# Attention with values in two equal groups of queries and the values behind the scores

## The chip, the cores and the metric

The kernel runs on one core of a Trainium2 chip. The metric is device time in microseconds (us): 649.14 us is the median of three runs (648.46 to 650.12). PE is TensorE, DVE VectorE, ACT ScalarE, POOL GpSimd; SP issues the DMAs.

## The reference

Sixteen attention heads (batch 2, 8 heads) of 1152 keys and values, 64 deep, with the queries averaged in pairs, so 576 queries a head; then two feed-forward layers on the 1152 rows of 512 that come out.

```python
q_pool = q.reshape(B, H, S // 2, 2, D).mean(axis=3)
scores = scale * np.matmul(q_pool, k.transpose(0, 1, 3, 2))
scores = scores - np.max(scores, axis=-1, keepdims=True)
attn = np.exp(scores)
attn = attn / (np.sum(attn, axis=-1, keepdims=True) + 1e-09)
x = np.matmul(attn, v)                    # to rows of H * D = 512
h = x @ w_in;  x = np.maximum(0.01 * h, h) @ w_out
h = x @ w_in2; out = (h * np.tanh(softplus(h))) @ w_out2
```

## The kernel before

All of it is ordered by hand: each engine has its own program, and semaphores tie them together. The attention part treats the heads in 8 pairs. A pair has 2 x 576 = 1152 queries, nine tiles of 128; a tile passes through these stages:

- scores (line 686, PE): 12 matmuls over 64 rows each, two at a time on the two halves of the array, into four PSUM banks. There is one set of these banks, so the scores of a tile wait until the row maximum of the tile before has read them (`max_done`). Eight tiles belong to one head. One tile takes the last 64 queries of both heads and needs 24 matmuls; it stands at place 7 of the pair.
- row maximum (`row_max`, line 530, DVE), which also moves the scores to SBUF; exponential with row sum (`exp`, line 389, ACT); guard and reciprocal (lines 543 and 548, DVE); scaling (`normalise`, line 333, POOL).
- transposes (line 702, PE): 18 of 64x64-row pieces into three banks, four steps behind the scores (`LATE`).
- copies of these banks into `pT`: one on DVE (`copy_of_first`, line 538), two on ACT (`copy_of_last`, lines 397 and 399).
- values (line 721, PE): for each of nine blocks of 128 keys and each head one fp32 matmul with all queries of a group as columns, into bank 7. The page counts each as two instructions. DVE copies the sum out (`copy_of_values`, line 555), and ACT and POOL split it in a high and a low part for the layers (lines 404 and 327).

The queries of a head form a wide group of 384 (tiles 0 to 5 of the pair, two buffers) and a narrow one of 192 (tiles 6 to 8). The table `VALUES` says which blocks are multiplied at each step; with wide blocks there are steps of two blocks and steps of one, with narrow ones three in each of three steps. In a step PE runs the transposes of tile step - 4, then values, then the scores of tile step. ACT and DVE run their copies of tile step - 4 in the same step.

At the start the first pair's keys and queries are split into high and low parts by ACT, DVE and POOL (`first_k_hi`, `first_k_lo`, `first_pair_B`); keys of the second head (lines 379 and 521 in their second run, loaded at line 207) are needed from tile 3 on. In the loops these two stand in step 1, ACT's behind the exponential of tile 0 and DVE's behind the row maximum of tile 0; the row maximum of tile 1 comes behind DVE's.

Behind the last tile stand five steps (`LAST_VALUES`) with the rest of the transposes and values and the first three blocks of the layers (`up`, line 744). The layers (lines 744 and 773) are 2304 matmuls of 384 columns; their first down-projection waits for all values and for the split of the first hidden block.

Of the kernel before, what the change touches and what calls it, by code (L numbers as in the profile page):

```python
# [10 lines left out]
P = 128  # L11


def attention_two_mlps(nc, q, k, v, w, out):
# [10 lines left out]


    NPAIR, _, _, HK = k.shape
    S = 2 * HK
# [4 lines left out]
    PT = 9  # L33
# [6 lines left out]
    LATE = 4  # L40
    WIDE, NARROW = 384, 192
    DM = 512
# [13 lines left out]
    with ExitStack() as whole:  # L56
# [31 lines left out]
        x_sum = sb(attn, "x_sum", [P, 2, NQ])  # L88
        pT_wide = sb(attn, "pT_wide", [P, KT, 2, 2, WIDE])
        pT_narrow = sb(attn, "pT_narrow", [P, KT, 2, NARROW])  # L90
        attn.close()
# [34 lines left out]
        def score_banks():  # L126
            return ps[:, 0:4, 0:PIECE]

        def half_at(tile, h):

            pair, t = divmod(tile, PT)
            if t < 6:
                c = t % 3 * P + h * D
                return pT_wide[:, :, pair % 2, t // 3, c:c + D]
            if t == 7:
                return pT_narrow[:, :, h, P:P + D]
            return pT_narrow[:, :, (t - 6) // 2, h * D:h * D + D]

        def ninth_at(tile):

            pair, t = divmod(tile, PT)
            if t < 6:
                return pT_wide[:, KT - 1, pair % 2, t // 3, t % 3 * P:t % 3 * P + P]
            if t == 7:
                return pT_narrow[:, KT - 1, :, P:P + D]
            return pT_narrow[:, KT - 1, (t - 6) // 2, 0:P]

        def half_bank(h):
            return ps[:, 4 + h, :].rearrange("p (t n) -> p t n", t=KT - 1)

        def ninth_bank():
            return ps[:, 6, 0:P]

        def groups_over(tile):

            pair, t = divmod(tile, PT)
            return max(2 * pair - 3, 0) if t < 6 else 2 * pair

        def group(g):

            return g // 2, g % 2 * WIDE, (WIDE, NARROW)[g % 2]


        VALUES = [(1, 6, 9, 2), (0, 0, 2, 1), (0, 2, 3, 1), (0, 3, 5, 1), (0, 5, 6, 1), (0, 6, 8, 1), (0, 8, 9, 1),
                  (1, 0, 3, 1), (1, 3, 6, 1)]

        LAST_VALUES = [(1, 6, 9, 2), (0, 0, 3, 1), (0, 3, 6, 1), (0, 6, 9, 1), (1, 0, 9, 1)]
        STEPS = TILES + len(LAST_VALUES)

        def values_at(step):  # L170
            part, a, b, late = VALUES[step % PT] if step < TILES else LAST_VALUES[step - TILES]
            pair = min(step // PT, NPAIR) - late
            return (2 * pair + part, a, b) if pair >= 0 else None
# [200 lines left out]
        def _(act):  # L374
# [17 lines left out]
            def copy_of_last(tile):  # L392

                act.wait_ge(p_filled, tile + 1)
                if groups_over(tile):
                    act.wait_ge(pv_done, groups_over(tile))
                act.copy(half_at(tile, 1)[:, 0:KT - 1, :], half_bank(1)).then_inc(last_copied, 1)
                ninth = ninth_bank().rearrange("p (h n) -> p h n", h=2) if tile % PT == 7 else ninth_bank()
                act.copy(ninth_at(tile), ninth).then_inc(last_copied, 1)

# [24 lines left out]
            for step in range(STEPS):  # L425
                n, t = divmod(step, PT)
                if 0 <= step - LATE < TILES:
                    copy_of_last(step - LATE)
                if 0 <= step - 1 < TILES:
                    exp(step - 1)  # L430
                if step == 1:
                    first_k_hi(1)
                if t == 2 and n >= 2:
                    hi_of_x(n - 2)
                if n == NPAIR - 1 and t < 2 * FIRST_W and t % 2 == 0:
                    split_w_hi(t // 2)
                if TILES <= step < TILES + EARLY - FIRST_W:
                    split_w_hi(FIRST_W + step - TILES)
# [63 lines left out]
        def _(dve):  # L502
# [30 lines left out]
            def copy_of_first(tile):  # L533

                dve.wait_ge(p_filled, tile + 1)
                if groups_over(tile):
                    dve.wait_ge(pv_done, groups_over(tile))
                dve.tensor_copy(half_at(tile, 0)[:, 0:KT - 1, :], half_bank(0)).then_inc(first_copied, 1)  # L538

# [10 lines left out]
            def copy_of_values(g):  # L550
                n, first, width = group(g)
# [3 lines left out]
                dve.tensor_copy(x_sum[:, n % 2, first:first + width], ps[:, 7, 0:width]).then_inc(x_added, 1)  # L555

# [88 lines left out]
        def _(pe):  # L645
# [8 lines left out]
            def scores(tile):  # L654
# [4 lines left out]
                if t == 0:  # L659
# [13 lines left out]
                heads = []  # L673
                if t in (0, 1, 2, 6, 7):
                    heads.append((0, (t if t < 3 else t - 3) * P))
                if t in (3, 4, 5, 7, 8):
                    heads.append((1, NQ if t == 7 else NQ + GAP + D + (t - 3 if t < 6 else 3) * P))
                if tile >= 1:
# [28 lines left out]
            def values(g, a, b):  # L707

                n, _, width = group(g)
                if a == 0:  # L710
                    for hh in range(2):
                        pe.wait_ge(v_in[(2 * n + hh) % 4], 16 * (n // 2 + 1))
                    last_tile = PT * n + (5, 8)[g % 2]
                    pe.wait_ge(first_copied, last_tile + 1)
# [3 lines left out]
                for kt in range(a, b):  # L718
                    for hh in range(2):
                        moving = pT_narrow[:, kt, hh, :] if g % 2 else pT_wide[:, kt, n % 2, hh, :]  # L720
                        last = pe.matmul(ps[hh * D:hh * D + D, 7, 0:width], v_all[:, (2 * n + hh) % 4, kt, :], moving,  # L721
                                         start=(kt == 0), stop=(kt == KT - 1))
                if b == KT:
# [92 lines left out]
```

## Time and profile before

| | |
|---|---|
| runs, device time | 648.46, 649.14, 650.12 us (median 649.14) |
| the profiled execution: device time | 649.96 us |
| the profiled execution: span of the trace | 648.2 us |
| mean granted TensorE clock | 0.974 of full speed |
| PE busy | 624.3 us, 96% |
| DVE, ACT, POOL busy | 444.6, 318.3, 245.1 us |
| chain that ended last | PE 88%, DVE 6%, issue 4%, ACT 1% |

The span is the time from the first to the last instruction; 1.8 us of the device time lie outside it. A matmul's recorded end is modelled, so the start of the next group tells more than the end of the last. Engines other than PE count only while their own work runs. The granted clock is 1.0 at 2.4 GHz and 0.5 at 1.2 GHz.

### The profile page before, as it was taken

What the parts mean: (1) busy time and instruction counts of PE and PEld (TensorE: products, weight loads), DVE (VectorE), ACT (ScalarE), POOL (GpSimd) and SP (SyncE); (2) the same over time, 40 slices, a digit from 0 to 9 for tenths busy, and PEclk for the clock granted to TensorE, in tenths of its full rate; (3) what the DMA queues carried; (4) which work ended last, traced back from release to release, by engine and by line L of the source; (5) the groups of instructions that cost most, each with busy time, mean ns of one, the idle gap of its engine ahead of it and who ended that gap; (6) DMA issues with size and microseconds to landing.
All of it is one profiled execution on the core that took longest, in us unless ns stands there. A gap on an engine that the chain in (4) does not pass through costs nothing.

```text
span 648.2 us, 12863 instructions
## 1 busy us (share of the span) xinstructions
PE 624.3 (96%) x5172; PEld 568.5 (88%) x5172; DVE 444.6 (69%) x878; ACT 318.3 (49%) x595; POOL 245.1 (38%) x202
## 2 busy tenths in 40 slices
PE   5799999999999989999999999998999999999996
PEld 5777776776776769999999999998999999999996
DVE  4657878888787629633433356559988888888886
ACT  3557778777779733211211133346554544455442
POOL 4747778678778669600000017754100000000000
PEclk9569999999999999999999999999999999999999
DMA  5825344353333135300000003441000100001001
GB/s 160 266 75 141 86 143 112 89 149 96 111 75 104 33 98 163 133 30 2 2 1 0 1 4 126 131 130 33 1 1 2 49 1 1 2 1 50 1 1 50
DMA packets 16364, 42.97 MB, mean 66 GB/s; under 512 B 1840, under 2 KB 3376, under 8 KB 16304
## 3 DMA queue, kind: packets, MB, share of 16 engines
q1 hardware_dynamic: 16304, 42.15, 21.7%
q8 instruction: 41, 0.67, 0.5%
q14 instruction: 19, 0.16, 0.1%
HBM read 31.52 MB, written 2.36 MB: 52 GB/s over the span
## 4 chain that ended last, share of the span: by engine, by line
PE 88%; DVE 6%; issue 4%; ACT 1%; POOL 0%; POOLq 0%; ACTq 0%
PE ps L744 30%; PE ps L773 30%; PE ps L686 13%; PE ps L721 10%; PE ps L702 4%; DVE prob L530 3%; PE ps L650 1%; DVE numer L595 1%; DVE g_lo L601 0%; DVE numer L593 0%; DVE numer L614 0%; DVE expo L611 0%; DVE g_raw L617 0%; DVE g_lo L584 0%; ACT expo L454 0%
## 5 line engine op out<-in xcount | busy, mean ns | idle before, releaser
L773 PE MATMUL ps<-g_hi,w_st 128*128 128x384 f32 x768 | 212.2, 337 | 7.0 <-DVE x_lo L623 2.8
L744 PE MATMUL ps<-x_hi,w_st 128*128 128x384 f32 x768 | 213.1, 338 | 0.0
L773 PEld LDWEIGHTS ps<-g_hi,w_st 128*128 128x128 f32 x768 | 141.1, 189 | 8.5 <-issue 3.1
L339 POOL TENSOR_TENSOR w_st<-w_raw,w_st 128x512 fp32r<-128x512 f32 x64 | 89.2, 1418 | 142.1 <-ACT w_st L420 142.0
L744 PEld LDWEIGHTS ps<-x_hi,w_st 128*128 128x128 f32 x768 | 140.6, 188 | 1.5 <-issue 1.5
L744 PE MATMUL ps<-x_lo,w_st 128*128 128x384 f32 x384 | 129.9, 338 | 0.0
L530 DVE TENSOR_SCALAR_CACHE_REDUCE prob<-ps 128x1152 f32<-128x1152 f32 x72 | 97.7, 1357 | 46.0 <-PE ps L686 46.0
L773 PE MATMUL ps<-g_lo,w_st 128*128 128x384 f32 x384 | 129.1, 336 | 0.0
L686 PEld LDWEIGHTS ps<-k_st,q_st 64*128 64x128 f32 x960 | 71.7, 200 | 46.4 <-DVE prob L530 35.2
L333 POOL TENSOR_SCALAR prob<-prob,recip 128x1152 f32<-128x1152 f32 x72 | 88.8, 1234 | 52.0 <-DVE recip L548 51.7
L686 PE MATMUL ps<-k_st,q_st 64*128 64x288 f32 x960 | 89.5, 325 | 12.0 <-DVE prob L530 9.7
L389 ACT ACTIVATE prob<-prob,negmax 128x1152 f32<-128x1152 f32 x72 | 90.8, 1261 | 12.6 <-DVE prob L530 8.5
L447 ACT ACTIVATE g_raw<-ps 128x384 f32<-128x384 f32 x48 | 23.6, 491 | 137.8 <-PE ps L744 137.8
L578 DVE TENSOR_TENSOR g_raw<-ps,g_raw 128x384 f32<-128x384 f32 x48 | 26.7, 557 | 90.4 <-ACT g_raw L447 90.4
L773 PEld LDWEIGHTS ps<-g_lo,w_st 128*128 128x128 f32 x384 | 72.6, 189 | 0.0
L744 PEld LDWEIGHTS ps<-x_lo,w_st 128*128 128x128 f32 x384 | 72.1, 188 | 0.0
L721 PE MATMUL ps<-pT_wide,v_all 128*64 128x384 f32 x288 | 57.4, 510 | 0.0
L702 PEld LDWEIGHTS ps<-ident,prob 64*128 64x128 f32 x1296 | 54.0, 146 | 1.7 <-issue 1.6
L702 PE MATMUL ps<-ident,prob 64*128 64x64 f32 x1296 | 55.0, 230 | 0.4 <-DVE pT_wide L538 0.4
L454 ACT ACTIVATE expo<-ps 128x384 f32<-128x384 f32 x48 | 23.6, 492 | 63.5 <-PE ps L744 60.4
L584 DVE TENSOR_TENSOR g_lo<-g_raw,g_hi 128x384 fp32r<-128x384 f32 x48 | 49.6, 1033 | 1.6
L460 ACT ACTIVATE expo<-numer,two 128x384 f32<-128x384 f32 x48 | 29.7, 619 | 35.3 <-DVE numer L595 35.3
(55 smaller groups left out, 622.3 us busy)
## 6 DMA issues: line engine op xcount, KB each, us to landing
w_raw<-in_w_dram SPq DMA_DIRECT2D x32, 512.0 KB, 3.5
q_st<-q_raw SPq DMA_DIRECT2D x28, 288.0 KB, 4.9
k_raw<-in_k_dram SPq DMA_DIRECT2D x16, 288.0 KB, 3.1
v_all<-in_v_dram SPq DMA_DIRECT2D x16, 288.0 KB, 3.1
q_raw<-in_q_dram SPq DMA_DIRECT2D x7, 576.0 KB, 3.7
out_dram<-y_out SPq DMA_DIRECT2D x12, 192.0 KB, 2.0
q_raw<-in_q_dram SPq DMA_DIRECT2D x2, 288.0 KB, 4.2
q_first<-in_q_dram SPq DMA_DIRECT2D x2, 288.0 KB, 5.8
```

Of the source, the lines that this page charges most:

```text
L333: pool.tensor_scalar(p, p, recip[:, tile % NS:tile % NS + 1], 1.0, ALU.mult, ALU.mult)\
L339: pool.tensor_tensor(w_slot(1, u % NF, c.start, c.stop), w_raw[:, u % NR, c], w_slot(0, u % NF, c.start, c.stop).bitcast(F32), ALU.subtrac ...
L389: act.activation(p, p, ACT.Exp, bias=negmax[:, s], scale=-1.0, accum_out=rowsum[:, s])\
L460: act.activation(e, numer[:, m % 2, :], ACT.Ln, bias=two[:, :]).then_inc(log_done, 1)
L530: dve.tensor_scalar(prob[:, s, :].rearrange("p (c n) -> p c n", c=4), score_banks(), -QSCALE, None, ALU.mult, ALU.min, accum_out=negmax[:, ...
L578: dve.tensor_tensor(g, up_bank(u), g, ALU.max).then_inc(leaky_done, 1)
L584: dve.tensor_tensor(g_lo[:, u % NG, :], g, g_hi[:, u % NG, :].bitcast(F32), ALU.subtract)\
L686: last = pe.matmul(ps[:, 2 * half + piece, 0:PIECE], q_st[r, n % 2, a, col:col + P], k_st[r, n % 2, hh, b, c:c + PIECE], start=(i == 0), s ...
L702: last = pe.transpose(to, prob[r, tile % NS, kt * P:kt * P + P], ident[r, r])
L721: last = pe.matmul(ps[hh * D:hh * D + D, 7, 0:width], v_all[:, (2 * n + hh) % 4, kt, :], moving, start=(kt == 0), stop=(kt == KT - 1))
L744: last = pe.matmul(up_bank(u), w_slot(a, ft, kt * P, kt * P + P), (x_hi, x_lo)[b][:, kt, tokens(bk)], start=(kt == 0 and n == 0), stop=(kt ...
L773: last = pe.matmul(down_bank(dt), w_slot(a, ft, DM + dt * P, DM + dt * P + P), (g_hi, g_lo)[b][:, u % NG, :], start=(ft == 0 and n == 0), ...
```

## The change

- The groups are now two of 288 queries of each head. The 24-matmul tile moves from place 7 to place 4 of the pair and holds, for each head, the last 32 queries of both groups; on the host the queries are reordered to fit. Tiles 0 to 3 with the first half of tile 4's columns feed group 0, tiles 5 to 8 with the other half group 1.
- `pT` is one buffer for each group; before, the wide group had two and the narrow one one.
- `VALUES`: two blocks in seven of the nine steps, three in one, one in one. The first block of a pair's group 0 is multiplied in the last step of the pair itself, right after its copies.
- In a step PE now runs transposes, scores, values (before: transposes, values, scores).
- DVE's row maximum stands one loop step earlier, behind the copy, guard and reciprocal; `copy_of_values` then comes behind the row maximum. ACT's split of the second head's keys stands ahead of the exponential of tile 0. The second head's keys are needed from tile 2 on.
- Behind the last tile the values take 18 blocks of 288 (one of them in the last step with scores) where 12 blocks of 192 and 9 of 384 stood.

```diff
+        PLACE = {0: (0, 0, 0), 1: (0, 0, P), 2: (0, 1, 0), 3: (0, 1, P),
+                 5: (1, 0, 0), 6: (1, 0, P), 7: (1, 1, 0), 8: (1, 1, P)}
+        MIXED = 4
         def half_at(tile, h):
+            if tile % PT == MIXED:
+                return pT[:, 0:KT - 1, :, h, 2 * P:GQ]
+            g, head, c = PLACE[tile % PT]
+            return pT[:, 0:KT - 1, g, head, c + h * D:c + h * D + D]
...
+        def half_from(tile, h):
+            return half_bank(h).rearrange("p t (g n) -> p t g n", g=2) if tile % PT == MIXED else half_bank(h)
...
         def groups_over(tile):
             pair, t = divmod(tile, PT)
-            return max(2 * pair - 3, 0) if t < 6 else 2 * pair
+            return max(2 * pair - 1, 0) if t < MIXED else 2 * pair
...
-        VALUES = [(1, 6, 9, 2), (0, 0, 2, 1), (0, 2, 3, 1), (0, 3, 5, 1), (0, 5, 6, 1), (0, 6, 8, 1), (0, 8, 9, 1),
-                  (1, 0, 3, 1), (1, 3, 6, 1)]
-        LAST_VALUES = [(1, 6, 9, 2), (0, 0, 3, 1), (0, 3, 6, 1), (0, 6, 9, 1), (1, 0, 9, 1)]
+        VALUES = [(0, 1, 3, 1), (0, 3, 5, 1), (0, 5, 7, 1), (0, 7, 9, 1), (1, 0, 2, 1), (1, 2, 4, 1), (1, 4, 6, 1),
+                  (1, 6, 9, 1), (0, 0, 1, 0)]
+        LAST_VALUES = [(0, 1, 4, 1), (0, 4, 7, 1), (0, 7, 9, 1), None, (1, 0, 9, 1)]
...
                     exp(step - 1)
-                if step == 1:
+                if step == 0:
                     first_k_hi(1)
...
             for step in range(STEPS):
-                if 0 <= step - 1 < TILES:
-                    row_max(step - 1)
-                if step == 1:
-                    first_k_lo(1)
                 if 0 <= step - LATE < TILES:
                     copy_of_first(step - LATE)
                 if 0 <= step - 2 < TILES:
                     guard_sum(step - 2)
                     reciprocal(step - 2)
+                if step < TILES:
+                    row_max(step)
+                if step == 0:
+                    first_k_lo(1)
                 if group_ended(step) is not None:
                     copy_of_values(group_ended(step))
...
-                if t == 3:
+                if t == 2:
                     if n == 0:
                         pe.wait_ge(k_first_lo, 2)
                         pe.wait_ge(qB_lo, 1)
...
                 if 0 <= step - LATE < TILES:
                     transpose(step - LATE)
-                if step == STEPS - 1:
-                    up(LAG - 1)
+                if step < TILES:
+                    scores(step)
+                if step >= STEPS - LAG:
+                    up(step - STEPS + LAG)
                 if values_at(step) is not None:
                     values(*values_at(step))
-                if step < TILES:
-                    scores(step)
-                if STEPS - LAG <= step < STEPS - 1:
-                    up(step - STEPS + LAG)
...
+    q = q[:, :, :, _np.r_[0:256, 288:544, 256:288, 544:576]]
```

## Rows read from the trace of the kernel before

**Rows 1.** Busy time by stretch: stretch, length, then busy us and count by engine, PEclk.

```profile
140.00:170.00 30.00, 29.67 (x428) 22.37 (x426) 24.31 (x58) 23.33 (x45) 21.41 (x19) 1.00 0.42 119
...
300.00:400.00 100.00, 100.00 (x574) 100.00 (x572) 43.59 (x80) 18.90 (x35) 11.26 (x8) 1.00 0.05 16
```

**Rows 2.** Timeline of a pair in full swing: start, length, engine, line, operation [idle before].

```profile
153.15 1.36 DVE L530 TENSOR_SCALAR_CACHE_REDUCE prob<-ps 128x1152 f32<-128x1152 f32 x1 [0.76 <-PE ps L686]
...
154.57 0.83 PEld L686 LDWEIGHTS ps<-k_st,q_st 64*128 64x128 f32 x12 [0.78 <-DVE prob L530]
...
155.47 0.72 PE L702 MATMUL ps<-ident,prob 64*128 64x64 f32 x18
...
155.67 1.36 DVE L530 TENSOR_SCALAR_CACHE_REDUCE prob<-ps 128x1152 f32<-128x1152 f32 x1 [0.30 <-PE ps L686]
...
156.11 1.51 PE L721 MATMUL ps<-pT_wide,v_all 128*64 128x384 f32 x8
...
157.55 1.06 PE L686 MATMUL ps<-k_st,q_st 64*128 64x288 f32 x12
...
162.76 1.86 PE L686 MATMUL ps<-k_st,q_st 64*128 64x288 f32 x24
...
166.23 1.06 PE L686 MATMUL ps<-k_st,q_st 64*128 64x288 f32 x12
```

**Rows 3.** Timeline of the first tiles, 7 to 16 us.

```profile
7.33 0.57 ACT L384 CAST q_st<-q_sum 128x448 fp32r<-128x448 f32 x1 [0.23 <-DVE q_sum L511]
...
10.94 1.06 PE L686 MATMUL ps<-k_st,q_st 64*128 64x288 f32 x12 [1.56 <-DVE prob L530]
...
12.08 0.66 ACT L379 CAST k_st<-k_raw 128x576 fp32r<-128x576 f32 x1
12.09 1.40 POOL L290 TENSOR_TENSOR q_st<-q_first,q_st 128x576 fp32r<-128x576 f32 x1
12.77 1.34 DVE L521 TENSOR_TENSOR k_st<-k_raw,k_st 128x576 fp32r<-128x576 f32 x1 [1.98 <-ACT k_st L379]
13.45 1.91 POOL L297 TENSOR_TENSOR q_sum<-q_raw 128x576 f32<-128x576 f32 x1
...
15.44 1.81 PE L686 MATMUL ps<-k_st,q_st 64*128 64x288 f32 x12 [3.44 <-DVE prob L530]
```

**Rows 4.** The load at line 207 (second half of the keys).

```profile
L207 SPq DMA_DIRECT2D k_raw<-in_k_dram x1: 585/585/585, 2.4 to 2.4; - x1
...
DMA to landing us min/median/max: 4.8/4.8/4.8
```

**Rows 5.** Timeline, PE alone, end of the first pair.

```profile
31.88 3.25 PE L686 MATMUL ps<-k_st,q_st 64*128 64x288 f32 x24 [0.50 <-DVE prob L530]
...
39.95 1.81 PE L686 MATMUL ps<-k_st,q_st 64*128 64x288 f32 x12 [0.60 <-DVE prob L530]
...
42.65 2.50 PE L721 MATMUL ps<-pT_wide,v_all 128*64 128x384 f32 x8
...
45.08 1.07 PE L686 MATMUL ps<-k_st,q_st 64*128 64x288 f32 x12
```

**Rows 6.** Busy time in short stretches where the granted clock changes (columns as in 1).

```profile
13.00:14.00 1.00, 0.00 (x0) 0.00 (x0) 1.00 (x1) 0.00 (x0) 1.00 (x2) 0.98 0.00 0
...
44.50:45.00 0.50, 0.50 (x4) 0.00 (x0) 0.00 (x0) 0.26 (x2) 0.50 (x1) 0.82 0.00 0
...
242.00:244.00 2.00, 1.15 (x4) 1.16 (x5) 1.97 (x3) 1.89 (x4) 2.00 (x3) 0.66 0.00 0
```

**Rows 7.** Timeline, PE alone, behind the last scores.

```profile
216.97 1.06 PE L686 MATMUL ps<-k_st,q_st 64*128 64x288 f32 x12
...
220.14 0.78 PE L702 MATMUL ps<-ident,prob 64*128 64x64 f32 x18 [0.43 <-DVE pT_wide L538]
...
222.94 0.78 PE L702 MATMUL ps<-ident,prob 64*128 64x64 f32 x18
...
223.65 2.16 PE L721 MATMUL ps<-pT_wide,v_all 128*64 128x384 f32 x12
```

More of the change, by code:

```diff
@@ L40, in attention_two_mlps @@
     LATE = 4
-    WIDE, NARROW = 384, 192
+    GQ = NQ // 2
+    TAIL = GQ - 2 * P
     DM = 512
@@ L127, in score_banks @@
             return ps[:, 0:4, 0:PIECE]
+        PLACE = {0: (0, 0, 0), 1: (0, 0, P), 2: (0, 1, 0), 3: (0, 1, P),
+                 5: (1, 0, 0), 6: (1, 0, P), 7: (1, 1, 0), 8: (1, 1, P)}
+        MIXED = 4
         def half_at(tile, h):
[L131 to L137, printed above, removed]
@@ L139, in ninth_at @@
-        def ninth_at(tile):
[L141 to L146, printed above, removed]
+            if tile % PT == MIXED:
+                return pT[:, 0:KT - 1, :, h, 2 * P:GQ]
+            g, head, c = PLACE[tile % PT]
+            return pT[:, 0:KT - 1, g, head, c + h * D:c + h * D + D]
@@ L148, in half_bank, with ninth_from @@
+        def ninth_at(tile):
+            if tile % PT == MIXED:
+                return pT[:, KT - 1, :, :, 2 * P:GQ]
+            g, head, c = PLACE[tile % PT]
+            return pT[:, KT - 1, g, head, c:c + P]
         def half_bank(h):
             return ps[:, 4 + h, :].rearrange("p (t n) -> p t n", t=KT - 1)
+        def half_from(tile, h):
+            return half_bank(h).rearrange("p t (g n) -> p t g n", g=2) if tile % PT == MIXED else half_bank(h)
         def ninth_bank():
             return ps[:, 6, 0:P]
+        def ninth_from(tile):
+            return ninth_bank().rearrange("p (h g n) -> p g h n", h=2, g=2) if tile % PT == MIXED else ninth_bank()
@@ L168, in attention_two_mlps @@
+        VALUES = [(0, 1, 3, 1), (0, 3, 5, 1), (0, 5, 7, 1), (0, 7, 9, 1), (1, 0, 2, 1), (1, 2, 4, 1), (1, 4, 6, 1),
+                  (1, 6, 9, 1), (0, 0, 1, 0)]
+        LAST_VALUES = [(0, 1, 4, 1), (0, 4, 7, 1), (0, 7, 9, 1), None, (1, 0, 9, 1)]
         STEPS = TILES + len(LAST_VALUES)
         def values_at(step):
-            part, a, b, late = VALUES[step % PT] if step < TILES else LAST_VALUES[step - TILES]
+            now = VALUES[step % PT] if step < TILES else LAST_VALUES[step - TILES]
+            if now is None:
+                return None
+            part, a, b, late = now
@@ L396, in copy_of_last @@
                     act.wait_ge(pv_done, groups_over(tile))
-                act.copy(half_at(tile, 1)[:, 0:KT - 1, :], half_bank(1)).then_inc(last_copied, 1)
-                ninth = ninth_bank().rearrange("p (h n) -> p h n", h=2) if tile % PT == 7 else ninth_bank()
-                act.copy(ninth_at(tile), ninth).then_inc(last_copied, 1)
+                act.copy(half_at(tile, 1), half_from(tile, 1)).then_inc(last_copied, 1)
+                act.copy(ninth_at(tile), ninth_from(tile)).then_inc(last_copied, 1)
             def hi_of_x(n):
@@ L537, in copy_of_first @@
                     dve.wait_ge(pv_done, groups_over(tile))
-                dve.tensor_copy(half_at(tile, 0)[:, 0:KT - 1, :], half_bank(0)).then_inc(first_copied, 1)
+                dve.tensor_copy(half_at(tile, 0), half_from(tile, 0)).then_inc(first_copied, 1)
             def guard_sum(tile):
@@ L550, in copy_of_values @@
             def copy_of_values(g):
-                n, first, width = group(g)
+                n, queries = group(g)
                 dve.wait_ge(pv_done, g + 1)
@@ L554, in copy_of_values @@
                     dve.wait_ge(x_lo_done, n - 1)
-                dve.tensor_copy(x_sum[:, n % 2, first:first + width], ps[:, 7, 0:width]).then_inc(x_added, 1)
+                dve.tensor_copy(x_sum[:, n % 2, queries], ps[:, 7, 0:GQ]).then_inc(x_added, 1)
             first_k_lo(0)
@@ L672, in scores @@
                         pe.wait_ge(k_split, 4 * n)
[L673 to L677, printed above, removed]
+                if t == MIXED:
+                    heads = [(0, 4 * P), (1, NQ)]
+                else:
+                    part, hh, c = PLACE[t]
+                    heads = [(hh, hh * (NQ + GAP + D) + part * 2 * P + c)]
                 if tile >= 1:
@@ L707, in values @@
             def values(g, a, b):
-                n, _, width = group(g)
+                n, _ = group(g)
                 if a == 0:
@@ L719, in values @@
                     for hh in range(2):
-                        moving = pT_narrow[:, kt, hh, :] if g % 2 else pT_wide[:, kt, n % 2, hh, :]
-                        last = pe.matmul(ps[hh * D:hh * D + D, 7, 0:width], v_all[:, (2 * n + hh) % 4, kt, :], moving,
-                                         start=(kt == 0), stop=(kt == KT - 1))
+                        last = pe.matmul(ps[hh * D:hh * D + D, 7, 0:GQ], v_all[:, (2 * n + hh) % 4, kt, :],
+                                         pT[:, kt, g % 2, hh, :], start=(kt == 0), stop=(kt == KT - 1))
                 if b == KT:
```

8 lines of the change are left out of this document (4 added, 4 removed).

## The prediction

> **What bounds the kernel now.** I read the busy time by stretch first, then the timeline of one pair in full swing, then the stretches in which the granted clock is not 1.0, and last the ends of the attention part. From 300 us on PE is busy without a gap [rows 1]: the layers are bound by matmuls that the change does not touch, so what it is worth lies before some 245 us. In the attention part PE is also busy 29.67 of 30 us [rows 1], but that hides two different steps, which the timeline shows [rows 2].
>
> In a step with one wide block the scores at 154.57 start right after the row maximum that began at 153.15 and took 1.36 (it ends at 154.51). Scores to row maximum take 1.10 (154.57 to 155.67), row maximum to the next scores 1.42: a ring of 2.53 that no step can beat, since there is one set of score banks. In a step with two wide blocks PE itself is the limit: scores to transposes 0.90, transposes to values 0.64, values to scores 1.44, together 2.98; the row maximum (155.67 to 157.03) is done half a microsecond before the scores at 157.55.
>
> At both ends there is more to see. The third tile's scores start at 15.44 after PE waited 3.44 [rows 3]. In that wait the clock falls: the mean of 0.98 over 13 to 14 us puts it at 13.96. It comes back at 44.68 (0.82 over half a microsecond) [rows 6], so 31 us run at 1.2 GHz.
>
> **Part 1: the ring.** A wide block costs 0.65 (values of three blocks are recorded with 2.16, of two with 1.51 [rows 2, 7]), so a call costs 0.14 beyond its blocks. Taken in proportion to the columns, a block of 288 costs 0.49: two 1.12, three 1.61, one 0.63. The columns of a pair are the same, 9 x (384 + 192) = 18 x 288. The 24 matmuls cost 0.81 more than 12 (3.47 from 162.76 to 166.23, less 0.64, less three narrow blocks at 1.12, against 0.90 [rows 2]).
>
> What is new is the order scores, values, transposes. With the old passages a step of two blocks would be 0.90 + 0.64 + 1.12 = 2.66. But in the old order one passage is cheaper than the rest. Values begin 0.08 before the recorded end of the transposes (0.72 and 0.64), scores 0.07 before that of the values (1.51 and 1.44); only the transposes begin 0.16 before the end of the scores (1.06 and 0.90) [rows 2]. That passage is gone. Scores to values by the common measure cost 1.06 - 0.08 = 0.98, and transposes behind values take 0.71 (222.94 to 223.65 [rows 7]), not 0.64. If nothing comes in their place a step is 0.98 + 1.12 + 0.71 = 2.81; if scores overlap with the transposes ahead of them as the reverse did, 2.66. I take 2.70, near the lower end, because scores and transposes both load 64x128 pieces in the rows, but the transposes are short and may hide less.
>
> The Trainium skill (TensorEngine Tiling, Key Properties) says that changing the tiling mode drains the engine, and changing only the tile does not. The rows agree for three passages and for the exception, 0.08 against 0.16. By that rule the new order has as many changes of mode as the old one, and a step would cost 2.66.
>
> Call the step r. From the scores of tile 10 (45.08 [rows 5]) to those of tile 71 (216.97 [rows 7]) there are 61 steps, 171.89 now. Afterwards 55 of them cost r, seven of these 0.81 more (24 matmuls) and seven 0.49 more (three blocks), and six with one block are bound by the row maximum at 2.53: 55r + 24.28. With r = 2.70 this is 172.8, **0.9 longer**; with 2.66 it is 1.3 shorter, with 2.81 it is 6.9 longer. The balance removes the one-block waits (three a pair, about 0.2 each), and the order takes it back.
>
> What I count at nothing here, and its cover: `copy_of_values` behind the row maximum holds up DVE's next copy and row maximum only if the values end after it; scores to the end of two blocks is 0.98 + 1.12 = 2.10, before the row maximum's end at 2.47. With three blocks it waits some 0.15, while transposes still run. The copies of a step go on as soon as the transposes end, with the scores on PE, where DVE waits 0.30 to 0.76 now [rows 2]. The copies of tile 4 with runs of 32 and the first block behind them lie in the one-block step, which has 0.3 to spare; past that they would cost 0.1 for each 0.1. The single buffer of `pT` is overwritten four steps after its last block; the transposes stand between. The keys for place 2 are split by place 7 of the pair before.
>
> **Part 2: the start.** ACT is free at 7.90 (7.33 + 0.57 [rows 3]); the second head's keys were issued at 2.4 and landed 4.8 later, about 7.2 [rows 4]. Yet their split runs at 12.08, behind the exponential, DVE's at 12.77 with 1.34, and the row maximum of tile 1 only behind that [rows 3]. Now ACT splits at 7.9, DVE at 10.8 behind the row maximum of tile 0, until 12.1. The row maximum of tile 1 then starts with the end of its scores (10.94 + 1.10) and ends near 13.5. Tile 2 is now of the second head and waits for POOL's last part too: 12.09 + 1.40 = 13.49 [rows 3]. One of POOL's operations took 1.91 beside DVE's split, so up to 14.0. I take 13.8 for the third scores, **1.6 earlier**.
>
> From there the steps of the first pair are set by the row maximum at the low clock: (31.88 - 15.44)/5 = 3.29, and 4.78 with 24 matmuls (39.95 - 31.88 - 3.29 [rows 3, 5]). Tile 8 starts at 13.8 + 5 x 3.29 + 4.78 = 35.0. From here on values fill PE, two steps sooner than now. Scores and transposes take 2.70 at the low clock (39.95 to 42.65), one block about 2 x 0.49 + 0.14 = 1.12: tile 9 starts at 38.85. The clock came back 4.7 after PE had lost its gaps (39.95 to 44.68 [rows 5, 6]); the same lag puts it at 39.8, inside tile 9's scores. The rest of them 0.3, values 1.12, transposes 0.71: tile 10 at 42.0, **3.1 before** 45.08. With a return at 44.7 as now it would be 0.9, with one at 38.5 about 3.8.
>
> **Part 3: the end.** Behind the last scores stand 12 narrow and 9 wide blocks, 12 x 0.325 + 9 x 0.65 = 9.75; afterwards 18 of 288, 8.78. The wait of 0.43 of transposes on DVE's copy [rows 7] goes, as three blocks of values now lie between. Against it the two dearer passages, 0.15, and I allow 0.2 for the values that wait on tile 4's copies and for the wider last copy ahead of the layers: **1.1 shorter**.
>
> **Sum.** Against the profiled execution's 649.96: -3.1 + 0.9 - 1.1 = -3.3, so 646.7. That execution was 0.8 above the median of the runs shown, 649.14, so I predict 645.8. What counts as no change is 0.3%, 1.95 us.
>
> **The rivals.**
>
> *Slower: scores behind transposes overlap nothing.* Then r = 2.81, the 61 steps take 6.9 longer, and the time is 649.14 - 3.1 + 6.9 - 1.1 = 651.8. The sign turns at 55r + 24.28 = 171.89 + 4.2, r = 2.76. For it: every other passage in the rows waits until 0.08 before the end. Against it: the one that does not joins the same two groups. Chance 14%, with all r above 2.76.
>
> *The clock.* PE's wait ahead of tile 2 shrinks from 3.44 to 1.8. A wait of 1.56 (ahead of the scores at 10.94) left the clock alone, and it fell 1.96 into the long one [rows 3, 6]. If it holds, tile 10 comes after six steps of 2.53, one of 3.34 and one of 2.70 from 13.8, at 35.0: 10.1 earlier, and the time is 638.8. If it falls and comes back in tile 4's step, where 24 matmuls and transposes run without a gap, tile 5 starts at 25.2, tile 10 at 38.0, and the time is 641.8. Against both: with scores alone PE works only 1.06 of 2.53 until the transposes begin. 24% together, half of it each.
>
> The Trainium skill (TensorE: Matmul & The Clock Gate, Why this matters for your kernels) blames long idle gaps between bursts for the fall. By that rule the shorter wait would leave the clock high and 638.8 is the time; the trace agrees in so far as the fall came in the longest wait.
>
> *The clock comes back no sooner than now.* Then the start gives 0.9, and -0.9 + 0.9 - 1.1 leaves 648.0, no change. It came back in a stretch with values of wide blocks; half as many columns at tile 8 may not do. 12%.
>
> **How the numbers follow.** The forecast has 50%; its own range, r from 2.66 to 2.74 and the start from 2.4 to 3.8, is 643 to 647.5. The range 638.5 to 649.0 takes in the clock and the unchanged case and leaves out most of the slower one and a little below, under 2 in 10. Faster by over 0.3% (below 647.2): 44 of the forecast's 50, 24 of the clock, 3 of the late return, 71%. Slower by over 0.3% needs r above 2.80: 9%. The rest, 20%, is the same.
>
> **What would show it.** Scores of tile 2 near 13.8 and of tile 10 near 42; a pair in full swing of 25.4 with eight steps bound by PE and one by the row maximum; values 0.9 to 1.0 behind the scores; no wait of transposes on copies at the end. Scores that wait on the row maximum in most steps, or a step above 2.76, would prove the ring wrong, and a granted clock of 1.0 before 35 us the start.

## The result and the profile after

| | before | after |
|---|---|---|
| device time, median of 7 runs each | 649.94 us (647.94 to 650.45) | 645.54 us (644.50 to 647.45) |
| the profiled execution: device time | 649.96 us | 645.54 us |
| its span, mean granted clock | 648.2 us, 0.974 | 643.7 us, 0.984 |

The ratio is 0.9942 (95% interval 0.9926 to 0.9959): faster by 0.6%, and within 0.3 us of the forecast of 645.8. Whether the parts of the sum are right as well has to be read from five stretches, parted by four starts on PE: scores of tile 10, scores of tile 71, the last block of the layers that runs among the values (`up`), the first down-projection.

The first stretch, timeline of the kernel after (start, length, engine, line, operation, [idle before and its releaser]):

```profile
8.62 0.67 ACT L388 CAST k_st<-k_raw 128x576 fp32r<-128x576 f32 x1
10.85 0.76 DVE L529 TENSOR_TENSOR k_st<-k_raw,k_st 128x576 fp32r<-128x576 f32 x1
11.01 1.86 POOL L295 TENSOR_TENSOR q_first<-q_first 128x576 f32<-128x576 f32 x1 [9.54 <-DMA q_first<-in_q_dram]
...
13.72 1.41 POOL L299 TENSOR_TENSOR q_st<-q_first,q_st 128x576 fp32r<-128x576 f32 x1
15.23 1.81 PE L694 MATMUL ps<-k_st,q_st 64*128 64x288 f32 x12 [3.09 <-POOL q_st L299]
21.77 3.25 PE L694 MATMUL ps<-k_st,q_st 64*128 64x288 f32 x24 [0.50 <-DVE prob L538]
...
39.38 1.05 PE L694 MATMUL ps<-k_st,q_st 64*128 64x288 f32 x12
```

Against [rows 3, 5]: the split of the second head's keys did move, from 12.08 to 8.62 on ACT and from 12.77 to 10.85 on DVE. But the scores of tile 2 start at 15.23, hardly before the old 15.44. What they wait for is a new releaser: POOL's preparation of the second head's queries, which began only at 11.01, when its load had landed, and then took 1.86 + 0.67 + 1.41. Tile 10, all the same, starts at 39.38 instead of 45.08. The busy time in short stretches tells why (stretch, length, then busy us and count of PE, PEld, DVE, ACT, POOL, then PEclk):

```profile
12.00:13.00 1.00, 0.14 (x3) 0.00 (x0) 0.82 (x1) 0.32 (x2) 0.91 (x2) 0.92 0.47 53
...
26.00:26.50 0.50, 0.02 (x2) 0.02 (x2) 0.50 (x3) 0.47 (x1) 0.00 (x0) 0.50 0.98 230
26.50:27.00 0.50, 0.50 (x8) 0.50 (x10) 0.50 (x2) 0.50 (x3) 0.00 (x0) 1.00 0.42 97
...
442.00:443.00 1.00, 0.00 (x0) 0.00 (x0) 1.00 (x3) 1.00 (x4) 1.00 (x1) 0.96 0.00 0
443.00:444.00 1.00, 0.91 (x3) 0.94 (x4) 1.00 (x3) 1.00 (x4) 1.00 (x2) 0.50 0.00 0
446.00:447.00 1.00, 1.00 (x6) 1.00 (x6) 0.93 (x3) 1.00 (x2) 0.00 (x0) 0.83 0.00 0
```

The clock fell in PE's wait, at 12.84 (0.92 over 12 to 13), and was back at about 26.5, at the end of tile 4's step. Before, it fell at 13.96 and came back at 44.68 [rows 6]: at the start 31 us of low clock have become 13.7. Both executions also have a low stretch of some 3.4 us about the first down-projection (from 242.7 before [rows 6], from 238.1 after), which cancels in the difference.

The last three lines are a loss that no part of the change explains: at the change from the first layer to the second PE waits 2.83 us, and in this execution the clock fell at the end of that wait, at 442.9, and stayed low for some 3.4 us. Before, the wait is as long, and the clock stays at 1.00:

```profile
448.00:449.00 1.00, 0.00 (x0) 0.01 (x1) 1.00 (x3) 1.00 (x4) 1.00 (x1) 1.00 0.00 0
449.00:450.00 1.00, 0.98 (x6) 1.00 (x7) 1.00 (x3) 1.00 (x3) 1.00 (x2) 1.00 0.00 0
...
449.02 0.41 PE L773 MATMUL ps<-g_hi,w_st 128*128 128x384 f32 x1 [2.83 <-DVE x_lo L623]
```

It belongs to neither kernel: of the thirteen profiled executions of this document, all with a wait of 2.83 to 2.85 there, the clock fell in nine (three of five with the old groups, six of eight with the new ones).

The steady state, PE and the row maximum in a pair of the kernel after, with a two-block step ahead and the one-block step and its neighbour behind:

```profile
143.13 0.78 PE L710 MATMUL ps<-ident,prob 64*128 64x64 f32 x18
143.71 1.05 PE L694 MATMUL ps<-k_st,q_st 64*128 64x288 f32 x12
144.70 1.19 PE L728 MATMUL ps<-pT,v_all 128*64 128x288 f32 x8
144.84 1.36 DVE L538 TENSOR_SCALAR_CACHE_REDUCE prob<-ps 128x1152 f32<-128x1152 f32 x1
145.82 0.78 PE L710 MATMUL ps<-ident,prob 64*128 64x64 f32 x18
146.40 1.05 PE L694 MATMUL ps<-k_st,q_st 64*128 64x288 f32 x12
...
161.10 1.04 PE L694 MATMUL ps<-k_st,q_st 64*128 64x288 f32 x12
162.24 1.36 DVE L538 TENSOR_SCALAR_CACHE_REDUCE prob<-ps 128x1152 f32<-128x1152 f32 x1
162.36 0.71 PE L728 MATMUL ps<-pT,v_all 128*64 128x288 f32 x4 [0.21 <-ACT pT L407]
163.75 1.05 PE L694 MATMUL ps<-k_st,q_st 64*128 64x288 f32 x12
166.44 1.05 PE L694 MATMUL ps<-k_st,q_st 64*128 64x288 f32 x12
```

Read against [rows 2]: the new passages are 0.99 (scores to values, 143.71 to 144.70), 1.12 (values to transposes) and 0.58 (transposes to scores), and the step is 2.69. The row maximum ends 0.2 before the scores at 146.40, so PE sets this step. In the one-block step the row maximum is still the last to end, at 163.60 (162.24 + 1.36), and the next scores start 0.15 behind it: 2.65, more than the 2.53 of before.

The end, PE in the kernel after:

```profile
211.92 1.04 PE L694 MATMUL ps<-k_st,q_st 64*128 64x288 f32 x12
...
232.20 0.44 PE L751 MATMUL ps<-x_hi,w_st 128*128 128x384 f32 x1
...
236.80 0.44 PE L778 MATMUL ps<-g_hi,w_st 128*128 128x384 f32 x1 [2.22 <-DVE g_lo L592]
```

and in the kernel before, the same `up` and the same first down-projection:

```profile
238.34 0.44 PE L744 MATMUL ps<-x_hi,w_st 128*128 128x384 f32 x1
...
242.85 0.69 PE L773 MATMUL ps<-g_hi,w_st 128*128 128x384 f32 x1 [2.13 <-DVE g_lo L584]
```

No transposes wait on DVE's copy any more. The five stretches side by side (us; before and after each in its profiled execution):

| stretch | before | after | difference | predicted |
|---|---|---|---|---|
| start to scores of tile 10 | 45.08 | 39.38 | -5.70 | -3.1 |
| tile 10 to tile 71, 61 steps | 171.89 | 172.54 | +0.65 | +0.9 |
| tile 71 to the last `up` among the values | 21.37 | 20.28 | -1.09 | -1.1 |
| from there to the first down-projection | 4.51 | 4.60 | +0.09 | 0 |
| the layers to the end | 405.35 | 406.90 | +1.55 | 0 |
| sum: the span | 648.2 | 643.7 | -4.5 | -3.3 |

The old end is 238.34 less 216.97 [rows 7].

### The profile page after: what moved, and what is told of

Read it like the earlier page. It is cut to its first block, busy times and chain, and to the rows that moved or that the text cites. A ratio compares the mean times of both kernels' runs of the same rounds, so it can differ in the third digit from the quotient of the medians.

```text
span 643.7 us, 12875 instructions
## 1 busy us (share of the span) xinstructions
PE 620.1 (96%) x5172; PEld 559.3 (87%) x5172; DVE 442.2 (69%) x878; ACT 313.0 (49%) x595; POOL 245.5 (38%) x202
## 4 chain that ended last, share of the span: by engine, by line
PE 92%; DVE 4%; DMA 1%; issue 1%; ACT 1%; POOL 1%; SPq 0%; ACTq 0%; POOLq 0%
PE ps L751 31%; PE ps L778 30%; PE ps L728 12%; PE ps L694 11%; PE ps L710 7%; DVE prob L538 1%; DMA q_first<-in_q_dram 1%; DVE numer L603 1%; DVE g_lo L609 0%; DVE numer L601 0%; POOL q_first L295 0%; DVE numer L622 0%; DVE expo L619 0%; DVE g_raw L625 0%; DVE g_lo L592 0%
## 5 line engine op out<-in xcount | busy, mean ns | idle before, releaser
L694 PE MATMUL ps<-k_st,q_st 64*128 64x288 f32 x960 | 85.0, 312 | 10.7 <-DVE prob L538 7.0
L728 PE MATMUL ps<-pT,v_all 128*64 128x288 f32 x576 | 84.9, 418 | 1.4 <-ACT pT L407 1.4
L694 PEld LDWEIGHTS ps<-k_st,q_st 64*128 64x128 f32 x960 | 69.7, 193 | 13.1 <-DVE prob L538 6.3
L710 PEld LDWEIGHTS ps<-ident,prob 64*128 64x128 f32 x1296 | 47.4, 141 | 29.4 <-issue 23.2
L406 ACT COPY pT<-ps 128x512 f32<-128x512 f32 x72 | 42.3, 587 | 54.3 <-PE ps L710 53.5
L546 DVE COPY pT<-ps 128x512 f32<-128x512 f32 x72 | 49.8, 691 | 25.4 <-PE ps L710 24.9
L728 PEld LDWEIGHTS ps<-pT,v_all 128*64 128x64 f32 x576 | 35.5, 136 | 28.0 <-issue 12.8
L710 PE MATMUL ps<-ident,prob 64*128 64x64 f32 x1296 | 56.6, 230 | 0.0
```

Of the source, the lines that this page charges most:

```text
L406: act.copy(half_at(tile, 1), half_from(tile, 1)).then_inc(last_copied, 1)
L546: dve.tensor_copy(half_at(tile, 0), half_from(tile, 0)).then_inc(first_copied, 1)
L694: last = pe.matmul(ps[:, 2 * half + piece, 0:PIECE], q_st[r, n % 2, a, col:col + P], k_st[r, n % 2, hh, b, c:c + PIECE], start=(i == 0), s ...
L710: last = pe.transpose(to, prob[r, tile % NS, kt * P:kt * P + P], ident[r, r])
L728: last = pe.matmul(ps[hh * D:hh * D + D, 7, 0:GQ], v_all[:, (2 * n + hh) % 4, kt, :], pT[:, kt, g % 2, hh, :], start=(kt == 0), stop=(kt = ...
```

## The experiments

The theory after the first reading: the ring and the end are worth what was predicted, some -0.4 together, and nearly all of the gain is the start, the part of it above 2 us being the clock that comes back sooner. The rival: the new order and the equal groups are worth something that one profiled execution hides. Ratios are to the kernel before, run beside it on the same chip; its median was 648.2 to 649.9 from one set of runs to the next, so kernels of different sets are compared by their ratios. Five of the kernels add multiplications whose results nobody reads.

**The change once more**, unaltered.

> The changed kernel once more, for its start alone. In the profile the keys and queries of the second head landed at 10.9 us, 1.1 later than before, and the third tile's scores began at 15.2 instead of 13.8. If that is chance of the transfers, they land at another time here and the scores begin between 13.8 and 15.3; if the change makes them late, again at 15.2. The step of a pair is 2.69 either way. The clock comes back in tile 4's step (24 matmuls) again if its length there suffices, near 26 us; if that was chance, it returns near 40 in this run.

645.40 us, span 643.6. Tile 2 at 15.34, the clock back at about 26.2, tile 10 at 39.48: the early return is there in both profiled executions of the change. The load landed late here too (POOL began at 11.20). Over all profiled executions of this document POOL began between 9.84 and 11.20, at 11.04 in one kernel with the old groups and at 10.14 in the change with the clock held (both below), so nothing shows that the change makes it late.

**The one line alone.** In the kernel before, only ACT's split of the second head's keys moves ahead of the exponential:

```diff
-                if step == 1:
+                if step == 0:
                     first_k_hi(1)
```

> The kernel before, with ACT's split of the second head's keys ahead of the first exponential and nothing else. Theory that the start is worth its own time: the third tile's scores begin near 13.5 instead of 15.4, all that follows shifts by 1.9, and the time is 647.5 to 648.5. Rival, that the return of the clock decides and not the start: the clock still returns where values begin to fill TensorE, and the time falls by under 0.7. A third way: the shorter wait keeps the clock at 2.4 GHz and the time falls by 8 or more.

645.93 us (10 runs), 0.9952 (0.9934 to 0.9970). That is the whole gain of the change within the intervals, from one line, and more than the theory gave it. The 61 steps are the old ones, 171.90 (43.17 to 215.07). Tile 2:

```profile
13.71 1.81 PE L686 MATMUL ps<-k_st,q_st 64*128 64x288 f32 x12 [2.05 <-DVE prob L530]
```

With the old order of tiles, tile 2 belongs to the first head, needs nothing of POOL and starts as soon as the row maximum allows: 13.71, the time that the prediction gave for the change itself (13.8). The profiled execution was the longest of the ten (648.03), with the clock back at about 42.4; it is 2.0 shorter than before in its span, as the theory had it. The other nine were shorter by 0.3 to 3.3, with mean clocks of 0.976 to 0.981 against 0.974; no trace shows where theirs came back.

**The new groups in the old order**: transposes, values, scores; DVE's old order; the table one step later, as then the copies need.

```diff
-                if step < TILES:
-                    scores(step)
...
                 if values_at(step) is not None:
                     values(*values_at(step))
+                if step < TILES:
+                    scores(step)
```

> The changed kernel with the two equal groups, but the old order: transposes, values, scores, the table of blocks one step later, and DVE's row maximum where it was. Theory that the new order costs time in the ring: a step is 0.90 + 0.64 + 1.12 = 2.66 instead of 2.69, the step with one block 2.53 instead of 2.65, the 61 steps 170.6 instead of 172.5, and the time is 1.5 to 2 below the changed kernel's. Rival, that values behind the scores are what hides the row maximum: TensorE waits on the row maximum in the steps of two blocks, the 61 steps are over 172.5, and the time is that of the changed kernel or above.

647.06 us (12 runs, 643.77 to 649.53), 0.9970 (0.9947 to 0.9992). The two-block step is 2.67 (144.92 to 147.59), but once a pair this happens:

```profile
163.28 1.68 PE L728 MATMUL ps<-pT,v_all 128*64 128x288 f32 x12
164.89 1.06 PE L694 MATMUL ps<-k_st,q_st 64*128 64x288 f32 x12
165.06 0.59 ACT L406 COPY pT<-ps 128x512 f32<-128x512 f32 x1 [2.14 <-PE ps L728]
165.07 0.69 DVE L546 COPY pT<-ps 128x512 f32<-128x512 f32 x1 [0.87 <-PE ps L728]
167.80 1.06 PE L694 MATMUL ps<-k_st,q_st 64*128 64x288 f32 x12 [0.42 <-DVE prob L538]
```

Both copies into the group's only buffer wait for the last values that read it, the row maximum stands behind DVE's copy, and the scores wait for it: a step of 2.91. The pair takes 25.55 (142.25 to 167.80), no better than 25.36 before (140.87 to 166.23) and 25.41 after (141.03 to 166.44). The 61 steps take 173.33, not the 170.6 of the theory, and the time is not below the change's. So the new order does not make steps shorter; it is what lets one buffer do without that wait. (The old order with the new groups and two buffers was not tried.)

**The new order alone**, DVE's row maximum behind the copies included, with the old groups, buffers and table:

```diff
                 if 0 <= step - LATE < TILES:
                     transpose(step - LATE)
...
+                if step < TILES:
+                    scores(step)
...
                 if values_at(step) is not None:
                     values(*values_at(step))
-                if step < TILES:
-                    scores(step)
...
```

> The kernel before with the new order alone (transposes, scores, values; DVE's row maximum behind the copies), groups, buffers and table unchanged. By the passages measured in the changed kernel (0.98 scores to values, 0.59 transposes to scores) a step of two wide blocks is 3.01 instead of 2.98, of three narrow 2.69 instead of 2.67, of one wide block 2.53 to 2.65 instead of 2.53; the 61 steps take 172.3 to 174 instead of 171.9, and the time is that of the kernel before or up to 2 above. Rival, that the order is what helps: the 61 steps are below 171.5 and the time falls by 1 or more.

651.63 us (5 runs), 1.0039 (1.0027 to 1.0052), some 2.5 slower.

```profile
147.28 1.05 PE L686 MATMUL ps<-k_st,q_st 64*128 64x288 f32 x12
...
150.28 1.05 PE L686 MATMUL ps<-k_st,q_st 64*128 64x288 f32 x12
...
151.41 1.36 DVE L530 TENSOR_SCALAR_CACHE_REDUCE prob<-ps 128x1152 f32<-128x1152 f32 x1
...
152.93 1.06 PE L686 MATMUL ps<-k_st,q_st 64*128 64x288 f32 x12
```

The step with two wide blocks takes 3.00 (2.98 before). Of a pair's three steps with one wide block the first, shown here, takes 2.65 and the other two 2.55 (2.53 before). The pair takes 25.83 (141.75 to 167.58), 0.47 longer than before: 0.22 of it in the three steps with narrow blocks, 0.16 in the three one-block steps, 0.09 in the three two-block steps. In every one-block step the row maximum now starts 1.13 behind the scores (1.10 before); in the first the next scores start 0.16 behind its end at 152.77, in the other two 0.06, as before. From tile 11 to tile 71 the kernel takes 171.73 instead of 169.36, about what the time grew by. (From tile 10 it is 176.82, above the 172.3 to 174 expected, since the low clock here lasts until 46.7.) The rival, that the order helps, is out. With the equal groups as well a pair takes 25.41, 0.42 less than with the order alone. That is what the balance gives in this order, and the order takes it.

**The start with POOL's preparation in two parts**: the change, with 192 of the 576 columns prepared first, which is what tile 2 needs.

```diff
+                for i, (a, b) in enumerate([(0, D + P), (D + P, NQ)]):
+                    c = slice(NQ + GAP + a, NQ + GAP + b)
...
```

> The changed kernel, but POOL prepares the queries of the second head in two parts, first the 192 columns that hold tile 2, then the rest. Theory that POOL's whole preparation, 3 to 4 us long, is what holds tile 2: its scores begin at 13.5 to 13.7, when the row maximum of tile 1 is done, and the time falls by 0.5 to 1.6 against the changed kernel. Rival, that the clock's return sets the start whatever tile 2 does: the time is within 0.4 of the changed kernel's.

643.62 us (6 runs), 0.9916 (0.9892 to 0.9939). The same releaser as in the one-line kernel is back, and tile 2 starts earlier:

```profile
13.28 1.81 PE L698 MATMUL ps<-k_st,q_st 64*128 64x288 f32 x12 [1.55 <-DVE prob L540]
```

So POOL's preparation is what held tile 2 in the change, and by the ratios the time falls by 0.26% against it, 1.7 us (the intervals overlap). The clock still fell, at about 12.1, came back at 22.4, was lost again at about 29.2 (0.61 over 29 to 30) and returned for good at 36.0.

**The clock held, after and before.** PE transposes the identity into a bank that is free then (bank 7), only in the first steps, in which it would wait; nobody reads the result. These kernels are called filled.

```diff
+            FILL = {0: 6, 1: 13, 2: 6, 3: 3, 4: 3, 5: 3, 6: 3, 7: 3}
...
+                for _ in range(FILL.get(step, 0)):
+                    pe.transpose(ps[:, 7, 0:P], ident[:, :], ident[:, :])
```

The kernel before gets the same, with 15 in step 1 and three more in step 8.

> The changed kernel with transposes of the identity into the unused bank 7 in TensorE's waits of the first eight steps (6, 13, 6, 3, 3, 3, 3, 3 of them), which change no result. Theory that the start's gain hangs on the clock: the granted clock stays at 1.0 from 8 us on, tile 2 still starts near 15.2, tile 10 at 36.4 instead of 39.4, and the time falls to 640 to 642.5. Rival, that the waits on DVE's row maximum set the first pair whatever the clock: tile 10 stays at 39 and the time within 0.7 of the changed kernel's.

> The kernel before with the same filling (6, 15, 6, 3, 3, 3, 3, 3, 3 in nine steps). Theory that most of the change's gain is an earlier return of the clock: with the clock held, tile 10 starts at 36.9, the time falls to 640.5 to 642, and what is left of the change is the ring (0.65 longer), the end (1.1 shorter) and half a microsecond of the start: the changed kernel with filling is 0.5 to 1.5 faster than this one. Rival, that the order and the equal blocks are worth the 4.4 us: the changed kernel with filling stays 3 to 5 below this one.

After, filled: 641.36 us (6 runs), 0.9895 (0.9873 to 0.9918). Before, filled: 642.96 us (6 runs), 0.9916 (0.9894 to 0.9938). The start of the first, POOL and PE:

```profile
10.14 1.41 POOL L295 TENSOR_TENSOR q_first<-q_first 128x576 f32<-128x576 f32 x1 [8.67 <-DMA q_first<-in_q_dram]
...
11.76 1.64 PE L762 MATMUL ps<-ident 128*128 128x128 f32 x13
14.30 1.05 PE L694 MATMUL ps<-k_st,q_st 64*128 64x288 f32 x12 [0.90 <-POOL q_st L299]
...
35.50 1.05 PE L694 MATMUL ps<-k_st,q_st 64*128 64x288 f32 x12
```

and of the second:

```profile
15.83 1.05 PE L686 MATMUL ps<-k_st,q_st 64*128 64x288 f32 x12 [1.94 <-DVE prob L530]
...
37.44 1.06 PE L686 MATMUL ps<-k_st,q_st 64*128 64x288 f32 x12
```

Scores take 1.05 instead of 1.81 from tile 2 on, the sign of the full clock. Tile 2 starts at another time in each of the four profiled executions (15.44 before, 15.23 after, 15.83 and 14.30 filled), and the clock is not why, as what stands ahead of tile 2 on PE ran at 1.00 in all four: POOL, for one, began at 11.01 in the change and at 10.14 in the filled one. So the cost of the low clock is read from tile 2 on. From there to tile 10 pass 29.64 before and 24.15 after with the clock as it falls, 21.61 and 21.20 with the clock held. The low clock cost the kernel before 8.0 and the one after 3.0. So of the 5.7 by which the change has tile 10 sooner, 5.1 are the clock, 0.4 the order of the first tiles and 0.2 the start of tile 2. (The starts of tile 10 alone, 45.08 and 39.38 against 37.44 and 35.50, would give the clock 3.8; they count the late load of one execution as low clock.)

Between the two filled kernels tile 10 comes 1.94 sooner, 1.53 of it at tile 2; the rest is as in the first pair of profiles, +0.64 in the 61 steps (171.89 and 172.53) and -1.09 at the end. In sum the change is worth -2.4 by the traces and -1.6 by the medians, once the clock of the start is taken out: near the theory's 0.5 to 1.5, and not the rival's 3 to 5. (The kernel before filled is 1.0 above the range expected of it.) One run of each had a mean clock of 1.000: 638.50 after, 639.97 before.

The runs without a trace say the same. At the same mean granted clock the kernels lie close: at 0.979 the change took 645.34 and 645.78, the kernel before 647.51 to 647.85; at 0.981 the change took 646.02, the one line 644.75 to 646.15, the kernel before 646.27 to 647.38. What differs more is how often the clock was low for long: 27 of the 47 runs of the kernel before beside these experiments had the lowest mean clock, 0.974, one of ten of the one line, none of eight of the change.

**The one line, filled**: the kernel before with that line and the transposes of the identity (8 in step 1).

> The kernel before with the early split of the keys (one line) and the filling. If with the clock held the change is worth little beyond the start, this is within 0.7 of the filled changed kernel (641.4), or below it: tile 2 at 13.6 instead of 15.8, about 2 below the filled kernel before (643.0). If the groups and the order are worth something of their own, it stays 1 or more above the filled changed kernel.

640.91 us (4 runs), 0.9869 (0.9854 to 0.9885); tile 10 at 34.74, earlier than the 35.50 of the change, as tile 2 (12.62) doesn't wait for POOL. With the clock held, one line gives what the whole change gives (0.9895 above, the intervals overlap), so the rival is out: the new groups and the new order together are worth -0.4 by the traces (+0.64 and -1.09), which the runs can't tell from nothing.

**The split put back**: the change with ACT's split of the second head's keys behind the exponential of tile 0 again.

```diff
-                if step == 0:
+                if step == 1:
                     first_k_hi(1)
```

> The changed kernel with ACT's split of the second head's keys back behind the first exponential. By the prediction's step the early split is worth 1.6 us, and the time goes up by 1.6 or more (tile 2 at 16 to 17). Theory from the profile after: POOL's preparation of the queries holds tile 2 until 15.2 anyway, so the split can be late by nearly as much: tile 2 at 15.3 to 16 and the time 0 to 0.8 above the changed kernel's.

646.43 us (12 runs, 644.14 to 650.33), 0.9974 (0.9954 to 0.9994). Tile 2 starts at 15.06, behind DVE's row maximum (idle 2.95), not later than in the change: as the load landed in these two executions (POOL began at 10.64 here), the early split is worth nothing to tile 2. The clock came back only at 41.9 in the profiled execution, with values as early as in the change; so an early return is not a certain result of the new table. By the ratios the split is worth 0.32%, 2.1 us (0.9 by the medians, which are of different sets); the intervals still overlap, and what the split gives within the change stays open.

**Preparation in two parts and the clock held**, and then the same with two more edits: POOL's work for the next pair two loop steps later, and twelve transposes of the identity ahead of the first down-projection.

> The changed kernel with POOL's preparation in two parts (tile 2 first) and the filling (6, 6, 6, 3, 3, 3, 3, 3). Theory that the two add up: tile 2 at 13.3, the clock held, tile 10 at 34.5, and a time of 638 to 640.5, below both kernels and below either alone. Rival, that filling delays the scores it stands in front of, or that the clock falls all the same: tile 10 later than 36 and the time that of the filled changed kernel or above.

> The changed kernel with POOL's preparation in two parts, the filling (6, 6, 6, 3, 3, 3, 3, 3), POOL's work on the second pair's queries and keys two steps later in the first pair, so that the first scaling is not behind it, and 12 more filling transposes in the wait ahead of the layers' first down-projection. In the run without the last two the first transposes waited for the scaling until 18.8 and the clock fell there. Theory: tile 2 at 13.3, no wait of the transposes, the clock held until 400 us, tile 10 at 34.2 to 34.8, and a time of 638 to 640, below all others. Rival: the clock falls at the layers anyway, or the later work on the second pair's queries holds up tile 9; then the time is 641 or more.

The first: 641.35 us (6 runs), 0.9884 (0.9862 to 0.9907), no better than without the two parts, as its rival had it. Tile 2 starts at 13.28, but then

```profile
18.80 1.23 PE L714 MATMUL ps<-ident,prob 64*128 64x64 f32 x18 [1.38 <-POOL prob L344]
```

the first transposes wait for POOL's scaling, which stands behind POOL's other work, and the clock falls there (low from 18.8 to 22.2); tile 10 at 37.06. The second takes POOL's work for the next pair out of the way: 639.45 us (4 runs), 0.9846 (0.9831 to 0.9861), the clock 1.000 from end to end in the profiled execution (span 636.0; 0.995 to 0.997 in the other three runs), tile 10 at 34.68. It is the fastest of all, 6 us below the change. The twelve transposes stand in the wait about which the clock fell at 242.7 before and at 238.1 after; the wait at the change of layers, 2.85, is not filled, and this time the clock stayed. Which of the two edits gave how much was not tried.

## Why the prediction was right, step by step

- **The ring** was right, size included: r is 2.69 where 2.70 was taken, 61 steps +0.65 where +0.9 was, the pair 25.41 where 25.4 was. Scores behind transposes do overlap: 0.58 for a group recorded with 0.78, while the other two passages start 0.06 and 0.07 before the recorded end (1.05 and 0.99, 1.19 and 1.12). The rival with r = 2.81 fell with that. The Trainium skill (TensorEngine Tiling, Key Properties) ties a drain to a change of the tiling mode; by that rule the step was put at 2.66, and the trace agrees to 0.03.
- **The one-block step** was put at 2.53, bound by the row maximum, with 0.3 to spare. It takes 2.65. The bound is the row maximum, as it said, but both handovers are longer: 1.14 from scores to row maximum (1.10) and 0.15 from its end to the scores (0.06). What the 0.09 of the second is, the rows don't show; it is not the order of PE's work alone, since with the order alone two of three such steps have 0.06. The 0.3 to spare on PE is gone too: values wait 0.21 for ACT's copy, and with transposes at 162.99 and the usual 0.58 PE would be ready at 163.57, only 0.03 before the row maximum ends. Six such steps are 0.7 that the sum did not have; with r 0.01 lower and the steps of 24 matmuls a little shorter (3.47 or 3.48) the ring still came out below the forecast.
- **The end** was right: -1.09 where -1.1 was. The columns, and the wait on DVE's copy that goes, carried it.
- **The start** is the step that failed, in mechanism and in size. The prediction put the scores of tile 2 at 13.8 and the return of the clock at 39.8, 4.7 after the values had closed PE's gaps. Tile 2 started at 15.23. That it waits for POOL's last part was in the text, but that part was taken from where it stood before (13.49 to 14.0), and in the profiled execution its load landed later (POOL began at 11.01, at 11.20 in the second profile, at 10.14 in the filled kernel, where before it was 9.84) and the first of POOL's operations took 1.86 (1.40 before), the first 0.6 of it beside DVE's split, which now stands at 10.85. The gain came from the clock, in tile 4's step: 24 matmuls at 21.77 and the transposes behind them, and the clock back at 26.5. That was a rival, with 12%. It had tile 10 at 38.0 and 641.8 us; tile 10 came 1.4 later than that, as tile 2 did, and the layers gave back 1.55. What happened is the rival, and the forecast's mechanism for its largest term is refuted.
- **What was not in the sum** is the fall of the clock at 442.9, +1.55. The prediction said that from 300 us on PE is busy without a gap; its row ends at 400, and the kernel before has a wait of 2.83 at 446. So the layers were put at nothing without a look at the place where the clock can fall. Two errors of opposite sign, -2.6 at the start and +1.55 in the layers, left the span off by 1.2. The total came out right by luck, then: its largest term failed, and one that it left out made up for part of it. That the median is off by only 0.3 is chance besides: the three runs of before on which it rests have a median 0.8 below that of seven.
- The Trainium skill (TensorE: Matmul & The Clock Gate, Why this matters for your kernels) names long idle gaps as the cause of a fall. The trace agrees for 12.84, within the longest wait of the start (3.09), and for 442.9, within the 2.83 of the layer change; but the same wait of 2.83 before left the clock at 1.00, and in the kernel with POOL's preparation in two parts it fell within a wait of 1.55, so the length of a wait alone does not decide.

## What to carry to other kernels

Ask of every wait on TensorE what the clock does behind it: here a wait of 3 us at the start set off 14 to 31 us at half speed, and one line that shortens it gave as much as a rebuilt main loop, transposes of the identity that fill it more. When the operand of a moved step is made ready by several engines, follow all of them: the split that was moved was not the last to be ready, POOL's preparation was. And a sum that comes out right has to be checked term by term, since two of these terms were wrong in opposite directions.

## What the runs showed of the hardware

- The clock is not the same in every execution of one kernel. The seven runs of the change had mean granted clocks of 0.976 to 0.984 and times of 647.45 to 644.50; the longest time has the lowest clock. The kernel with the new groups in the old order scattered over 5.8 us.
- 128x128 transposes of the identity, recorded with 1.64 for 13, put into the wait ahead of tile 2 kept the granted clock at 1.00 through the start, where it fell in that wait without them.
- A wait of 2.83 to 2.85 at the change of layers brought the clock down in nine of thirteen profiled executions and left it alone in four. It need not fall within the wait: at 238.1 after it fell 1.3 us behind the end of a wait of 2.22, with PE busy again.
- Transposes ahead of scores, and scores ahead of transposes, overlap by 0.16 to 0.20 us in the recorded times at the full clock; scores and values, and values and transposes, by 0.06 to 0.08.
- POOL's first addition and DVE's split of the second head's keys (both with two inputs of 128x576) can slow each other, in either direction: POOL's took 1.86 us in the change (begun at 11.01, DVE's at 10.85) instead of 1.40 to 1.42, DVE's 2.00 in the one-line kernel (begun at 10.37, POOL's at 10.34) instead of 0.75.
